# Delta-rule stage: heads of odd number with exchanged batches, three TT buffers, and another order of one step

**Profile.** How to read it: one execution, slowest core, us unless ns; L and a number is a source line. 1 busy time by engine, 2 the same in 40 slices (tenths; PEclk the granted TensorE clock), 3 DMA queues, 4 the chain that set the end, 5 groups by cost and what they waited for, 6 DMA issues and landing times.

```text
span 963.4 us, 27643 instructions
## 1 busy us (share of the span) xinstructions
PE 933.9 (97%) x11714; PEld 838.7 (87%) x11715; DVE 496.7 (52%) x994; ACT 445.0 (46%) x803; POOL 316.2 (33%) x305
## 2 busy tenths in 40 slices
PE   8999999999999997999999899999999999999998
PEld 4889888888888874999999698999989999999897
DVE  5666767678677653454645633333333343343332
ACT  5666666666665660455455333333333333332322
POOL 6456567566667653366465300000000000000000
PEclk9999999999999999999999999999999999999999
DMA  7343443544332311265665600010100200100200
GB/s 211 111 118 100 117 121 99 182 125 145 118 98 81 99 42 32 78 225 179 220 241 186 213 1 1 32 35 1 66 1 1 65 0 0 65 0 0 66 1 33
DMA packets 39224, 84.47 MB, mean 88 GB/s; under 512 B 9656, under 2 KB 29786, under 8 KB 36816
## 3 DMA queue, kind: packets, MB, share of 16 engines
q1 hardware_dynamic: 36176, 77.89, 25.9%
q0 software_dynamic: 2944, 5.05, 1.5%
HBM read 67.16 MB, written 17.42 MB: 88 GB/s over the span
## 4 chain that ended last, share of the span: by engine, by line
PE 90%; DVE 5%; DMA 2%; issue 1%; ACT 1%; POOL 1%; DVEq 0%; POOLq 0%
PE acc L1535 21%; PE h L1519 21%; PE h L1433 7%; PE acc L1447 7%; PE bX L812 4%; PE bX L829 3%; PE bU L833 3%; PE mb L886 3%; PE yb L902 3%; PE yb L895 3%; PE kb L923 3%; PE gB L852 2%; PE gA L852 2%; DVE X L658 2%; PE mb L910 2%; PE zb L873 2%
## 5 line engine op out<-in xcount | busy, mean ns | idle before, releaser
L1396 DVE SCALAR_TENSOR_TENSOR sqr<-h,relu 128x512 f32<-128x512 f32 x96 | 66.4, 692 | 183.7 <-ACT relu L1283 183.7
L1283 ACT ACTIVATE relu<-h 128x512 f32<-128x512 f32 x96 | 57.3, 597 | 191.8 <-PE h L1519 191.6
L1535 PE MATMUL acc<-w_hi,hl 128*128 128x384 f32 x384 | 129.7, 338 | 0.0
L1535 PE MATMUL acc<-w_hi,hh 128*128 128x384 f32 x384 | 129.6, 337 | 0.0
L1535 PE MATMUL acc<-w_lo,hh 128*128 128x384 f32 x384 | 129.1, 336 | 0.0
L658 DVE TENSOR_TENSOR X<-bX,cst 128x512 f16<-128x512 f32 x120 | 82.6, 689 | 89.8 <-PE bX L812 85.5
L1519 PE MATMUL h<-xh,w_hi 128*128 128x512 f32 x288 | 115.1, 400 | 0.0
L1519 PE MATMUL h<-xh,w_lo 128*128 128x512 f32 x288 | 114.0, 396 | 0.0
L1519 PE MATMUL h<-xl,w_hi 128*128 128x512 f32 x288 | 113.8, 395 | 0.0
L1399 DVE TENSOR_TENSOR hl<-sqr,hh 128x512 fp32r<-128x512 f32 x96 | 66.5, 692 | 67.1 <-ACT hh L1285 67.1
L1285 ACT ACTIVATE hh<-sqr 128x512 fp32r<-128x512 f32 x96 | 60.8, 633 | 73.1 <-DVE sqr L1396 73.1
(11 more groups left out here) (167 smaller groups left out, 1982.4 us busy)
## 6 DMA issues: line engine op xcount, KB each, us to landing
raw<-wts SPq DMA_DIRECT2D x18, 1536.0 KB, 6.8
kq<-kqT SPq DMA_DIRECT2D x24, 448.0 KB, 4.1
R<-kv SPq DMA_DIRECT2D x24, 384.0 KB, 4.3
x_rows<-xs SPq DMA_DIRECT2D x48, 192.0 KB, 4.4
rows_in<-x_rows SPq DMA_DIRECT2D x8, 768.0 KB, 4.6
kn<-k_rows SPq DMA_DIRECT2D x24, 192.0 KB, 2.6
out<-rows_out SPq DMA_DIRECT2D x24, 192.0 KB, 1.9
raw_w<-first_w SPq DMA_DIRECT2D x24, 128.0 KB, 3.5
```

The source lines that it names most:

```text
L1283: act.activation(relu[:, f % 2], hb[f % 2][:], ACT.Relu).then_inc(m_relu, 1)
L1396: dve.scalar_tensor_tensor(out=sqr[:, f % 2], in0=hb[f % 2][:], scalar=0.0, in1=relu[:, f % 2], op0=ALU.max, op1=ALU.mult).then_inc(m_sqr, 1)
L1535: last = pe.matmul(acc[sub][:, 0:DM], h[:, f % 4, sub * P:(sub + 1) * P], w[1][:, f // 8].rearrange("p (f d) -> p f d", f=8)[:, f % 8], st ...
```

**Old kernel.**

- time before, median of 3: 964.66 us (964.27 to 968.64)
- the profiled execution's own time: 965.13 us
- its span: 963.4 us
- busy share, PE / DVE / ACT / POOL: 97% / 52% / 46% / 33%
- PE busy, 60 to 340 us (delta rule): 272.3 of 280 us
- DVE / ACT busy in the same stretch: 201.4 / 177.8 us
- granted TensorE clock, 60 to 340 us: 1.00 in every stretch of 40 us

**Task.**

```python
def _attn_ref(q, k, v, beta):
    k_n = k / (np.linalg.norm(k, axis=-1, keepdims=True) + 1e-06)
    state = np.zeros((B, H, D, D), dtype=np.float32)
    for t in range(S):
        kt, vt, bt = (k_n[:, :, t], v[:, :, t], beta[:, :, t, None])
        y[:, :, t] = np.einsum('bhd,bhde->bhe', q[:, :, t], state)
        v_old = np.einsum('bhde,bhd->bhe', state, kt)
        state = state + bt[:, :, :, None] * np.einsum('bhd,bhe->bhde', kt, vt - v_old)
...
def _moe_ref(x, w_skip, w_gate, w1, w2):
    do_compute = x @ w_skip > 0
    # of these rows: xc + gate * (max(xc @ w1[e], 0) @ w2[e]), e = argmax(xc @ w_gate)
...
def _moe2_ref(x, w_in, w_out):
    h = np.maximum(x @ w_in, 0.0)
    return (h * h @ w_out).astype(np.float32)
```

**Change tried.** In heads of odd number the two batches' rows of q, k and of the state are exchanged (`kqT[:, :, :, 1::2]` reversed on the host), so that a head's quadrant matmuls on the state and on the keys contract rows of one half and write partitions of the other. Four consecutive matmuls (even head, odd head, two batches) then name four different 64x64 tiles. Even and odd heads write different PSUM banks: gA and gB hold even and odd heads, and `ky` and `mz` are two banks wide and replace kb, yb, mb and zb. The Gram matrices of all heads are one group instead of two. `correct` and `from_chunk` keep their diagonal tiles. TT gets a third buffer and Rs a second. The order of the step is another one on TensorE, VectorE, ScalarE and GpSimd; the transposes of xs and the logits move to the next step.

```diff
-        Rs, KG = sb("Rs", [P, H, D]), sb("KG", [P, 2, H, D])
+        Rs, KG = sb("Rs", [P, 2, H, D]), sb("KG", [P, 2, H, D])
...
-        TT = sb("TT", [P, 2, H, P], F16)
+        TT = sb("TT", [P, 3, H, P], F16)
...
-        bX, bU, gA, gB, zb, yb, kb, mb = (ctx.enter_context(nc.psum_tensor(n, [P, 512], F32)) for n in (
-            "bX", "bU", "gA", "gB", "zb", "yb", "kb", "mb"))
+        bX, bU, gA, gB = (ctx.enter_context(nc.psum_tensor(n, [P, 512], F32)) for n in ("bX", "bU", "gA", "gB"))
+        ky, mz = (ctx.enter_context(nc.psum_tensor(n, [P, 2, 512], F32)) for n in ("ky", "mz"))
+        mb, zb = mz[:, 0], mz[:, 1]
+        K_AT, Y_AT = 0, G * D
...
-        halves = (slice(0, G), slice(G, H))
+        halves = (slice(0, H, 2), slice(1, H, 2))
...
-        def of_state(b):
-
-            return slice(CH * b, CH * b + D)
+        def of_state(h, b):
+
+            at = CH * (b ^ h % 2)
+            return slice(at, at + D)
+
+        def of_parity(ps, at, h):
+
+            return ps[:, h % 2, at + D * (h // 2):at + D * (h // 2 + 1)]
+
+        def by_parity(ps, at):
+
+            return ps[:, :, at:at + G * D].rearrange("p a (k d) -> p k a d", d=D)
...
-                if post:
-                    pool.wait_ge(z0_copied, i)
-                    pool.tensor_tensor(RmZ[:], Rs[:], Z0[:], ALU.subtract).then_inc(rmz_ready, 1)
                 if inverse:
                     heads = slice(H * (i % 4), H * (i % 4 + 1))
                     if i % 4 == 0:
@@ -338,25 +352,42 @@
                         pool.wait_ge(s_full, i - 1)
                     pool.tensor_tensor(KG[:, par], R[:, par, :, 0:D],
                                        gain_r[:, heads].unsqueeze(2).broadcast_to([P, H, D]), ALU.mult).then_inc(kg_ready, 1)
+                if gram and i == -1:
+                    pool.wait_ge(in_first, 32)
+                    pool.wait_ge(consts_h, 2)
+
+                def expand(half):
+                    hs = halves[half]
+                    pool.wait_ge(ba_done[half], i + 2)
+                    pool.tensor_tensor(in_quadrants(Br[:, n, hs]),
+                                       BA[:, (i + 1) % BAB, hs, 0:CH].unsqueeze(2).broadcast_to([P, G, 2, CH]),
+                                       cst[:, C_ID:C_ID + P].rearrange("p (b c) -> p b c", b=2).unsqueeze(1)
+                                       .broadcast_to([P, G, 2, CH]), ALU.add).then_inc(br_ready[half], 1)
+
+                def begin(half):
+                    hs = halves[half]
+                    pool.wait_ge(br_ready[half], i + 2)
+                    if i >= 2:
+                        pool.wait_ge(dz_full, i - 1)
+                    pool.tensor_tensor(TT[:, (i + 1) % 3, hs], Br[:, n, hs], bc(near[:], G),
+                                       ALU.mult).then_inc(ttin_ready[half], 1)
+
+                if gram:
+                    expand(0)
+                    if i == -1:
+                        begin(0)
+                if post:
+                    pool.wait_ge(z0_copied, i)
+                    pool.tensor_tensor(RmZ[:], Rs[:, n], Z0[:], ALU.subtract).then_inc(rmz_ready, 1)
+                if gram:
+                    expand(1)
+                    if i >= 0:
+                        begin(0)
+                    begin(1)
...
                 def transposed(half, ps):
                     if gram:
                         act.wait_ge(tr_full[half], i + 2)
-                        copy(act, T[:, n, halves[half]].rearrange("p h t -> p (h t)"), ps, tin_ready[half])
+                        copy(act, T[:, n, halves[half]], ps.rearrange("p (h t) -> p h t", h=G), tin_ready[half])
 
                 if i % 4 == 2 and i < PAIRS - 2:
                     root(i // 4 + 2)
+                from_x(0)
+                from_u(0)
+                if i == PAIRS:
+                    exponents(0)
                 if post:
                     act.wait_ge(z0_full, i)
                     copy(act, Z0[:], by_heads(zb), z0_copied)
-                if i == PAIRS:
-                    exponents(0)
-                from_x(0)
-                from_u(0)
+                if inverse:
+                    act.wait_ge(r_ready, i + 1)
+                    copy(act, Rp[:, 0], Rs[:, par], r_high)
                 if i == 0:
                     squares(5, 1, 2)
                 elif 1 <= i <= PAIRS - 7:
                     squares(i + 6, (i + 6) % 4, (i + 6) // 4 + 1)
                 from_x(1)
+                from_u(1)
+                if lg:
+                    act.wait_ge(xt_full, i - 1)
+                    copy(act, xTs[:, par].rearrange("p a t -> p (a t)"), gA[:, 0:DM], xts_ready)
+                from_x(2)
                 if post:
                     act.wait_ge(er_ready, i)
                     copy(act, Ep[:, 0], Er[:], e_high)
-                from_u(1)
-                from_x(2)
+                from_u(2)
+                if post:
+                    act.wait_ge(in_w[n], 16 * ((i - 1) // 2 + 1))
+                    copy(act, w_hi[:, (i - 1) * W_PART:i * W_PART], raw_w[:, n], w_hi_done)
+                transposed(0, gA[:])
+                if i == -1:
+                    root(1)
+                from_x(3)
                 if post:
                     act.wait_ge(dz_full, i)
                     copy(act, Z[:], by_heads(zb), z_ready)
-                from_u(2)
-                if inverse:
-                    act.wait_ge(r_ready, i + 1)
-                    copy(act, Rp[:, 0], Rs[:], r_high)
+                from_u(3)
+                transposed(1, gB[:])
                 if post:
-                    act.wait_ge(in_w[n], 16 * ((i - 1) // 2 + 1))
-                    copy(act, w_hi[:, (i - 1) * W_PART:i * W_PART], raw_w[:, n], w_hi_done)
                     act.wait_ge(y_full, i)
                     if i >= 3:
                         act.wait_ge(x_stored[n], 32 * ((i - 1) // 2))
-                    copy(act, xs[:, n], yb[:, 0:DM], xs_ready)
-                from_x(3)
-                from_u(3)
-                transposed(0, gA[:])
-                if i == -1:
-                    root(1)
-                transposed(1, gB[:])
-                if post:
-                    act.wait_ge(xt_full, i)
-                    copy(act, xTs[:, n].rearrange("p a t -> p (a t)"), yb[:, 0:DM], xts_ready)
+                    copy(act, xs[:, n].rearrange("p (k a d) -> p k a d", a=2, d=D), by_parity(ky, Y_AT), xs_ready)
                 from_u(LAST)
                 if i == -1:
                     squares(4, 0, 2)
...
+                gram_drain(0)
+                if inverse:
+                    dve.wait_ge(ks_full, i + 1)
+                    dve.wait_ge(v_scaled, i + 1)
+                    if i >= 2:
+                        dve.wait_ge(rmz_ready, i - 1)
+                    dve.tensor_tensor(paired(Rs[:, par]), paired(R[:, par, :, D:2 * D]), by_parity(ky, K_AT),
+                                      ALU.subtract).then_inc(r_ready, 1)
+                level(1)
+                gram_drain(1)
+                level(2)
+                if inverse:
+                    dve.wait_ge(r_high, i + 1)
+                    dve.tensor_tensor(Rp[:, 1], Rs[:, par], Rp[:, 0], ALU.subtract).then_inc(r_low, 1)
+                if post:
+                    dve.wait_ge(bz_full, i)
+                    dve.wait_ge(rmz_ready, i)
+                    dve.tensor_tensor(Er[:], RmZ[:], by_heads(mb), ALU.subtract).then_inc(er_ready, 1)
+                level(3)
+                if post:
+                    dve.wait_ge(e_high, i)
+                    dve.tensor_tensor(Ep[:, 1], Er[:], Ep[:, 0], ALU.subtract).then_inc(e_low, 1)
                 if lg:
                     take_logits(i - 2)
                 if ranked is not None:
                     take_ranks(ranked)
-                    place_sums(ranked)
-                    place_ids(ranked)
-                if norming:
-                    norms_first(i // 4 + 2)
-                if marking is not None:
-                    mark_best(marking)
-                    mark_ties(marking)
-                level(1)
-                if post:
-                    dve.wait_ge(bz_full, i)
-                    dve.wait_ge(rmz_ready, i)
-                    dve.tensor_tensor(Er[:], RmZ[:], by_heads(mb), ALU.subtract).then_inc(er_ready, 1)
-                gram_drain(0)
-                level(2)
-                if post:
-                    dve.wait_ge(e_high, i)
-                    dve.tensor_tensor(Ep[:, 1], Er[:], Ep[:, 0], ALU.subtract).then_inc(e_low, 1)
-                gram_drain(1)
                 if i == PAIRS:
                     mark_best(BATCHES - 1)
                     mark_ties(BATCHES - 1)
@@ -713,21 +749,19 @@
                     place_ids(BATCHES - 1)
                     count(BATCHES - 1)
                     gates_last(0)
-                if inverse:
-                    dve.wait_ge(ks_full, i + 1)
-                    dve.wait_ge(v_scaled, i + 1)
-                    if post:
```

(227 more changed lines are left out.)

2 lines of the change are left out of this document (removed).

**Predicted.** The prediction took TensorE's matmuls to bound the delta rule: 1.4 us less matmul time and new waits of about 0.5 us, net 1.2 us a step over 23 steps. 964.7 - 27.6 = 937 us, 8 times in 10 between 926 and 956.

**Effect.** Change in run time: +1.0%.

The changed kernel takes 975.33 us (median of 4 runs, 973.01 to 976.98) against 964.96 us before: ratio 1.0103, 95% interval 1.0080 to 1.0125. It is slower by 10 us, where 28 us less were forecast and 956 us was the upper bound of the range.

A forecast was written before the change was run, and what follows sets the result against it.

The forecast's parts named there:

- TensorE sets the pace of the delta rule: Delta rule: a step takes 14.52 us, its chain nearly all matmuls; TensorE waits for VectorE's X once a step, 0.46 us.
- Four tiles work at once: Gram groups and two state products: Gram falls from 2.04 to 1.06 us, each product to near 0.85 us; 1.4 us less per step.
- The floor: Matmul groups: 26.6 ns, reached by the change of state, read as about the least an instruction pair costs.
- The new order costs about 0.5 us of waits a step: Delta-rule step: ScalarE's copies of T and VectorE's drains show up in one or two places, for about 0.5 us.
- saves most of the 0.46 us wait for X: Start of each delta-rule step: the whole Gram group behind level 0 covers most of TensorE's 0.46 us wait for VectorE's X.
- the longer tail costs 1 us: Logits and transposes that move a step later, together with the longer tail, cost about 1 us.
- Net 1.2 us over 23 alike steps: Whole delta rule: a net saving of 1.2 us a step over 23 steps, 28 us.
- The sum: Whole kernel: 964.7 - 27.6 = 937 us was the forecast time.
- The strongest way to the slow side: Quadrants sharing rows or output partitions do not overlap; the order adds 0.4 us a step: 974 us. Slower by over 0.5%: 0.08.

**Why the prediction was wrong.**

The main cause of the slower time is that TensorE stood still for late instructions and then ran at half clock. With the changed kernel's transfers merely spread over the step, and no instruction of a computing engine changed, it takes 949.4 us instead of 975.3 us: ratio 0.9856 to the kernel before instead of 1.0103, 24 us.

- *TensorE sets the pace of the delta rule.* Right: it was busy for 272 of 280 us before. The chain of the step that the prediction read is not quite all matmuls, though: 2.9 of its 14.5 us are VectorE's work, beside which TensorE was busy with other groups.
- *Four tiles work at once and take 1.4 us off a step, because an instruction costs at least about 26.6 ns.* Right in kind. The floor was not one: products on the state went from 1.06 to 0.61 us, the change of state from 0.85 us to about 0.45 us, Gram from 2.04 to 1.03 us, about 2.3 us a step. With transfers spread, undoing the exchange alone costs 26 us (975.2 against 949.4 us), 1.1 us a step, so about half of the matmul time saved did not come through. TensorE's waits for VectorE's X in 280 us are 2.8 us in the one and 13.9 us in the other.
- *The new order costs about 0.5 us of waits a step and saves most of the 0.46 us wait for X; the longer tail costs 1 us.* Too small. The new order with the old diagonal tiles and spread transfers takes 975.2 us, 1.1% or 11 us more than the kernel before with spread transfers. TensorE's wait for ScalarE's copy of T ahead of a level (12.2 us in 280 us, none before) is the largest new row. By the two traces, 6 us of the 11 lie in the 23 steps, 0.3 us a step where the sum has 0.2, and some 5 us behind them, where 1 us was forecast; what makes up the 5 us was not taken apart. The version that also moves VectorE's side work takes 942.2 us (ratio 0.9782), so 7 us of the order's cost could be had back.
- *Net 1.2 us over 23 alike steps.* This is the step that failed. It multiplied a typical step and had no term for late instructions or for the clock. Eighteen steps did get shorter, by 0.6 us in the mean, 11 us together. The other five took 16.6 to 20.1 us, 21 us more than the same steps before. Three of them hold the longest pauses of TensorE, 3.0 to 3.4 us, which begin inside a group of matmuls and end 1.3 to 1.5 us after a 16 KB packet of kind instruction has landed, with the DMA queues full; 6.8 to 13.7 us at half clock stand behind each. The fourth has a wait of 1.1 us for X and a stop of 1.2 us for instructions. The fifth has no such stop: a wait of 1.8 us for X, which is the order's doing, brought 6.8 us at half clock. With the transfers spread, these five steps take 23 us less.
- *What ties the loss to instructions and transfers.* Adding eight 1.5 MB loads to the kernel before gave it the same pauses and 1.8%; moving the block bounds in the changed kernel by 64 tiny matmuls moved the pauses and took 6 us off; cutting its two 1.5 MB weight loads, which no engine waited for then, took 9 us off. The kernel before had packets as late as the changed one, 9.5, 7.8 and 7.8 us after the one ahead, and only the first of these stopped it, for 1 us. Spreading the transfers gave it nothing (ratio 1.0009), and gave the new order with the old tiles at most 3 us. This speaks for the faster matmuls as what makes a late block cost time; the prediction took the quiet trace of before for a property of the stage.
- *The sum.* 964.7 - 27.6 leaves out the 1 us of the line ahead of it; 938 us would have been the figure, which changes nothing.
- *The strongest way to the slow side: quadrants do not overlap.* They do. A forecast of 974 us for that was right by accident.

By the ratios, the terms are -26 us for the tiles, +11 us for the order and +24 us for late instructions and clock, with 1 us for the spread transfers in the kernel before; they give the +10 us measured by construction, since each is a difference of two neighbours in one row of versions. The 24 us are not split into pauses and half clock. Not shown is what decides whether a pause is followed by half clock and for how long: the same 1.8 us wait for X brought 6.8 us in the changed kernel and none in the versions with the loads cut or the block bounds moved, and stops of 2.89 us brought 3.4 us in one version and 13.7 us in another. That the late packets are TensorE's is inferred from their number (54 in 280 us, for 13,197 recorded matmuls and weight loads). That GpSimd's products lengthen VectorE's Rp subtraction (0.55 us alone, 1.43 us in the median beside them) is read from overlaps in the trace; no run took GpSimd's product away.

**What to carry to other kernels.**

When matmuls that pace a stage get faster, look at what feeds TensorE besides its operands: small matmuls of 16 to 19 ns use up instruction blocks fast, and transfers that nobody waits for can hold those blocks up. Spread large prefetches and put periodic loads at different points of a step: 24 us here in the version with the faster matmuls, nothing in the kernel before, so such a repair has to be tried together with the change that needs it. Read the step times one by one and the granted clock beside them before taking a mean, since stops of 1.8 to 3.4 us made single steps up to 8.7 us longer.

**What the runs showed of the hardware.**

- A pause of TensorE for 2.89 us in the kernel before with added loads was followed by 13.7 us at half clock, 1.2 GHz; one of 1.77 us by 10.2 us; three deliberate pauses of 3.8 to 5.6 us by 3.4 to 6.8 us, part of it still in the pause. The Trainium skill (TensorE: Matmul & The Clock Gate, What's actually happening) says that the throttled state is the default one and activity releases it; the fall behind each of these pauses agrees. A wait of 1.8 us for X was followed by 6.8 us at half clock in the changed kernel and by none in two other versions.
- Instructions come to TensorE in 16 KB packets (inferred from their number) over the same DMA engines as data, 1.4% of these engines' time from 60 to 340 us, and with a DMA share of 0.95 one came too late by 3.4 us. The Trainium skill (Runtime: NRT & Kernel Launch, Instruction fetch mechanics) describes blocks of that size and calls their fetch hidden, because dispatch is slower than the fill. These traces differ, and the measurement decides: the stops of the changed kernel sum to 18.6 us ahead of the experts.
- VectorE's subtraction of two SBUF operands (128x384, to bf16) took 0.55 us with no product of GpSimd beside it and up to 2.4 us with one. The Trainium skill (SBUF — State Buffer, SBUF: two separate sides) gives the two engines a shared port pair that one holds for a whole instruction; the durations fit that.
